# A gated layer's weight pieces, last normalisation, token splits and last product rearranged, in a three-layer kernel

**Profiler page.** The page is one execution under the profiler, slowest core; times in us unless marked ns, Lnnn a source line. Parts: engine busy times, 40 slices in busy tenths (PEclk is TensorE's granted clock), DMA queues, the critical chain, the costliest instruction groups (busy, mean ns, idle before and its releaser), DMA issues.

```text
span 1178.4 us, 21093 instructions
## 1 busy us (share of the span) xinstructions
PE 1118.9 (95%) x6762; PEld 984.1 (84%) x6762; DVE 885.2 (75%) x1872; ACT 640.8 (54%) x1344; POOL 564.3 (48%) x524
## 2 busy tenths in 40 slices
PE   5889999999999999999998799999999999999996
PEld 2367777777778888888898799998999999999995
DVE  7988888888956676776775574646878878877878
ACT  7977778777844455555544445453353443443341
POOL 0067777777776453244243144545445454623332
PEclk9999999999999999999998989998999999999999
DMA  7834435262133234444344545264666686577654
GB/s 239 281 100 146 153 106 170 95 192 81 59 83 107 63 109 144 149 142 152 125 143 141 140 121 188 86 224 161 235 264 232 244 328 247 222 270 280 253 220 147
DMA packets 93739, 201.67 MB, mean 171 GB/s; under 512 B 7360, under 2 KB 56672, under 8 KB 89056
## 3 DMA queue, kind: packets, MB, share of 16 engines
q1 hardware_dynamic: 93664, 200.75, 49.5%
HBM read 152.36 MB, written 48.37 MB: 170 GB/s over the span
## 4 chain that ended last, share of the span: by engine, by line
PE 76%; DVE 9%; issue 5%; DMA 4%; ACT 2%; POOL 1%; DVEq 1%; SPq 1%; ACTq 0%; POOLq 0%
PE banks L1281 21%; PE banks L566 7%; PE bank L608 6%; PE bank L592 5%; PE banks L880 4%; PE banks L882 4%; PE banks L881 4%; PE bank L881 4%; PE bank L880 4%; PE bank L882 4%; PE bank L1332 3%; PE bank L1334 3%; PE bank L1333 3%; DMA down_store<-piece 3%; PE bank L614 2%
## 5 line engine op out<-in xcount | busy, mean ns | idle before, releaser
L1281 PE MATMUL banks<-w_rest,w_head 128*128 128x384 f32 x1368 | 264.0, 336 | 1.0 <-DVE elements L1296 0.9
L1281 PEld LDWEIGHTS banks<-w_rest,w_head 128*128 128x128 f32 x1368 | 240.9, 189 | 2.2 <-DVE elements L1296 2.0
L1380 POOL TENSOR_TENSOR w_rest<-elements,w_rest 128x384 fp32r<-128x384 f32 x126 | 129.5, 1041 | 224.3 <-ACT w_rest L1375 224.2
L1668 POOL TENSOR_TENSOR product<-raw_qk,product 128x512 fp32r<-128x512 f32 (+1 forms) x80 | 99.1, 1239 | 243.5 <-ACT product L1543 243.2
L1290 ACT ACTIVATE w_raw<-banks 128x384 f32<-128x384 f32 x144 | 70.5, 491 | 204.6 <-PE banks L1281 202.3
L1348 DVE TENSOR_TENSOR X<-X,bank 128x384 f32<-128x384 f32 x248 | 126.9, 549 | 45.3 <-PE bank L1334 44.5
L1593 DVE TENSOR_TENSOR raw_qk<-raw_qk 128x512 f32<-128x512 f32 (+1 forms) x80 | 96.6, 1208 | 84.4 <-ACT raw_qk L1033 84.3
L713 DVE CUSTOM_DVE_ANT_0 probs<-banks,bias 128x576 f32<-128x576 f32 (+1 forms) x160 | 119.6, 748 | 15.5 <-PE banks L566 7.2
L661 ACT ACTIVATE probs<-probs,by_row 128x576 f32<-128x576 f32 (+1 forms) x160 | 123.3, 771 | 10.1 <-DVE by_row L713 8.8
L675 ACT ACTIVATE probs_t<-bank 128x512 f32<-128x512 f32 (+1 forms) x160 | 87.3, 546 | 48.0 <-PE bank L592 48.0
L472 POOL TENSOR_SCALAR probs<-probs,by_row 128x576 f32<-128x576 f32 (+1 forms) x80 | 60.0, 750 | 109.6 <-PE banks L566 64.6
(11 more groups left out here) (151 smaller groups left out, 2654.7 us busy)
## 6 DMA issues: line engine op xcount, KB each, us to landing
w_head<-up_store SPq DMA_DIRECT2D x36, 1792.0 KB, 7.3
up_store<-piece SPq DMA_DIRECT2D x72, 256.0 KB, 2.3
raw_qk<-in_qk SPq DMA_DIRECT2D x30, 576.0 KB, 3.8
x_high<-down_store SPq DMA_DIRECT2D x18, 896.0 KB, 9.0
x_low<-down_store SPq DMA_DIRECT2D x18, 896.0 KB, 8.2
bias_scratch<-bias_stage SPq DMA_DIRECT2D x36, 288.0 KB, 3.2
bias<-bias_scratch SPq DMA_DIRECT2D x32, 288.0 KB, 3.3
down_store<-piece SPq DMA_DIRECT2D x36, 256.0 KB, 2.9
```

The costliest lines, as they stand in the source:

```text
L1281: last = self.nc.tensor.matmul(out, self.up_ring[v % 2][:, low_weight, at:at + P], self.tokens(v // (2 * NF2), i)[low_token][:, k, :], sta ...
L1380: eng.tensor_tensor(low, self.place_of_s(q, i), high.bitcast(F32), ALU.subtract).then_inc(self.s_low, 1)
L1668: pool.tensor_tensor(gl[f % 2][:, 0:n], g[:, 0:n], gh[f % 2][:, 0:n].bitcast(F32), ALU.subtract).then_inc(g_split, 1)
```

**Starting point.**

- time, median of 3: 1183.12 us (1181.3 to 1183.5)
- profiled execution: 1180.17 us, its span 1178.4 us, granted clock 0.987
- busy, share of the span: PE 95%, PE weight load 84%, DVE 75%, ACT 54%, POOL 48%
- chain that ended last: PE 76%, DVE 9%, issue 5%, DMA 4%, ACT 2%
- DMA: 201.67 MB, mean 171 GB/s

**Reference program.**

```python
x = _attn_ref(...)                       # (2304, 512)
h = x @ w_in                             # (2304, 2048)
x = (h * np.cos(h)) @ w_out              # (2304, 512)
rms = np.sqrt(np.mean(x * x, axis=-1, keepdims=True) + 1e-06)
xn = x / rms * rms_g
g = xn @ w_gate                          # (2304, 1536)
val = xn @ w_val
return (g * (1.0 / (1.0 + np.exp(-g))) * val @ w_out2).astype(np.float32)
```

**Modification.** It has four parts. The stage of a piece: the narrow piece of each unit gets a third buffer, and the three wide ones of a unit take turns in the two others; one more narrow piece (the fourth block of the last down unit) is split and stored to `corner_store`. The last tile's norm: the last down sums of the cosine layer are no longer parted around unit 2, and the mean, the spread and the keeping steps stand up to one unit earlier; the early token operations of the later passes stand one slot later, and GpSimd's last low part of a slot stands before them. The token splits: each low part is taken in two instructions of one half. The last slot: its down product is taken directly (8 outputs of 6 matmuls, 48 matmuls) in place of two Strassen sets (14 products of 3, 42 matmuls), with 4 high and 4 low parts for 7 and 7, 8 adds for 16, and no sums. It reads both rings of down weights and the corner, and waits for all three before its first matmul. The corner's load stands behind the two last down loads in the queue.

```diff
@@ -64,7 +64,8 @@
 DCOLS = WOPS * P
...
 PARTS = 4
-PIECES = (UP_UNITS + DOWN_UNITS) * PARTS
+PIECES = (UP_UNITS + DOWN_UNITS) * PARTS + 1
+WIDE_PARTS = (0, 2, 3)
 CHUNKS_A_UNIT = 3
@@ -1048,6 +1049,7 @@
 SUM_OF = {2: 1, 3: 2, 4: 4, 6: 3}
...
 LOW_ORDER = (0, 5, 2, 1, 3, 6, 4)
+LAST_ORDER = (0, 2, 1, 3)
 ALL_SETS = 2 * PASSES * NF2
...
@@ -1109,7 +1115,7 @@
-        self.stage = [sb(ctx, f"piece{i}", [P, 2, UNIT], F32R) for i in range(2)]
+        self.stage = [sb(ctx, f"piece{i}", [P, 2, UNIT if i < 2 else HALF * P], F32R) for i in range(3)]
         self.unit_sums = sb(ctx, "unit_sums", [P, 4, HALF * P], F32)
@@ -1152,39 +1158,55 @@
     def piece(self, n):
         sums = self.unit_sums[:, :, :].rearrange("p s m -> p (s m)")
+        if n == PIECES - 1:
+            return self.raw[:, 1, 0:HALF * P], 0, HALF * P
         return ((self.raw[:, 0, :], 0, UNIT), (self.raw[:, 1, HALF * P:UNIT], UNIT, HALF * P),
                 (sums[:, 0:UNIT], 3 * HALF * P, UNIT), (sums[:, UNIT:2 * UNIT], 5 * HALF * P, UNIT))[n % PARTS]
+
+    def stage_of(self, n):
+
+        k, part = divmod(n, PARTS)
+        if n == PIECES - 1 or part == 1:
+            return 2, k
+        m = len(WIDE_PARTS) * k + WIDE_PARTS.index(part)
+        return m % 2, m // 2
...
         source, _, wide = self.piece(n)
-        if part < 2:
+        ring, before = self.stage_of(n)
+        if n == PIECES - 1:
+            act.wait_ge(self.raw_in, 32 * k)
+        elif part < 2:
             act.wait_ge(self.raw_in, 32 * (k + 1))
...
             act.wait_ge(self.summed, 4 * k + part + 1)
-        if n >= 2:
-            act.wait_ge(self.piece_stored[n % 2], 32 * (n // 2))
-        act.activation(self.stage[n % 2][:, 0, 0:wide], source, ACT.Copy).then_inc(self.piece_high, 1)
+        if before > 0:
+            act.wait_ge(self.piece_stored[ring], 32 * before)
+        act.activation(self.stage[ring][:, 0, 0:wide], source, ACT.Copy).then_inc(self.piece_high, 1)
...
         source, _, wide = self.piece(n)
-        stage = self.stage[n % 2]
+        stage = self.stage[self.stage_of(n)[0]]
         dve.wait_ge(self.piece_high, n + 1)
...
-        k, stage = n // PARTS, self.stage[n % 2]
+        k, ring = n // PARTS, self.stage_of(n)[0]
+        stage = self.stage[ring]
         _, at, wide = self.piece(n)
...
         for part in range(2):
-            if k < UP_UNITS:
+            source = stage[:, part, 0:wide].bitcast(F32)
+            if n == PIECES - 1:
+                out = self.corner_store.rearrange("p (a c) -> p a c", a=2)[:, part, :]
+            elif k < UP_UNITS:
                 out = self.up_store[k, :, :].rearrange("p (a c) -> p a c", a=2)[:, part, at:at + wide]
-                source = stage[:, part, 0:wide].bitcast(F32)
             else:
...
                 source = stage[:, :, 0:wide].bitcast(F32).rearrange("p a (o b m) -> p a o b m", b=2, m=P)[:, :, :, part, :]
-            sp.dma_start(out, source).then_inc(self.piece_stored[n % 2], 16)
+            sp.dma_start(out, source).then_inc(self.piece_stored[ring], 16)
...
@@ -1247,7 +1269,9 @@
     def token_low(self, eng, r, i):
...
         high, low = self.tokens(r, i)
-        eng.tensor_tensor(low, self.place(r, i), high.bitcast(F32), ALU.subtract).then_inc(self.token_lows[i], 1)
+        for k in range(HALF):
+            eng.tensor_tensor(low[:, k, :], self.place(r, i)[:, k, :], high[:, k, :].bitcast(F32), ALU.subtract
+                              ).then_inc(self.token_lows[i], 1)
...
@@ -1347,6 +1371,57 @@
             dve.wait_ge(self.kept, len(KEEPS) * n + earlier[-1] + 1 if earlier else len(KEEPS) * (n - 1))
...
+    def last_weight(self, d, c, part):
+
+        b, op = d % 2, ((0, 1), (None, 2))[d // 2][c]
+        if op is None:
+            return self.corner[:, part, b * P:(b + 1) * P]
+        return self.down_ring[b][:, part, op * P:(op + 1) * P]
+
+    def last_bank(self, i):
+
+        bank = (1, 0, 3, 2)[i % 4]
+        return (self.up_banks if i >= 4 else self.down_banks)[bank], len(KEEPS) * (ALL_SETS - 4 + i // 4) + (4, 6, 7, 8)[i % 4]
+
+    def last_set(self, pe, i):
+
+        t, d = divmod(i, KC)
+        bank, kept = self.last_bank(i)
+        if d == 0:
+            pe.wait_ge(self.s_low, TOPS * (PASSES * NF2 - 1) + 2 * (t + 1))
+        if i == 0:
+            pe.wait_ge(self.corner_in, 16)
+            for b in range(2):
+                pe.wait_ge(self.down_in[b], 16 * PASSES * NF2)
+        pe.wait_ge(self.kept, kept)
+        out = bank[:, 0:TN]
+        for c in range(2):
+            high, low = (self.last_weight(d, c, part) for part in range(2))
+            gh, gl = (self.g[:, 1, 2 * c + t, part, :] for part in range(2))
+            self.nc.tensor.matmul(out, high, gh, start=c == 0, stop=False)
+            self.nc.tensor.matmul(out, high, gl, start=False, stop=False)
+            last = self.nc.tensor.matmul(out, low, gh, start=False, stop=c == 1)
+        last.then_inc(self.set_done, 1)
+
+    def last_keep(self, dve, i):
+        t, d = divmod(i, KC)
+        out = self.X3[:, d, self.columns(PASSES - 1, t)]
+        dve.wait_ge(self.set_done, TOPS * (ALL_SETS - 2) + i + 1)
+        dve.wait_ge(self.kept, len(KEEPS) * (ALL_SETS - 2))
+        dve.tensor_tensor(out, out, self.last_bank(i)[0][:, 0:TN], ALU.add).then_inc(self.kept, 1)
+
+    def last_high(self, act, j):
+        q, i = PASSES * NF2 - 1, LAST_ORDER[j]
+        act.wait_ge(self.s_ready, 4 * q + j + 1)
+        act.wait_ge(self.set_done, 2 * TOPS * (q - 1))
+        act.activation(self.g[:, 1, i, 0, :], self.h[1][i], ACT.Copy).then_inc(self.s_high, 1)
+
+    def last_low(self, pool, j):
+        q, i = PASSES * NF2 - 1, LAST_ORDER[j]
+        pool.wait_ge(self.s_high, TOPS * q + j + 1)
+        pool.tensor_tensor(self.g[:, 1, i, 1, :], self.h[1][i], self.g[:, 1, i, 0, :].bitcast(F32), ALU.subtract
+                           ).then_inc(self.s_low, 1)
+
     def s_sum(self, eng, q, i):
@@ -1429,7 +1504,7 @@
         k, phase = divmod((t - 1) * C1 + f, CHUNKS_A_UNIT)
...
             return None, ()
-        return k, ((0, 1), (2,), (3,))[phase]
+        return k, ((0, 1), (2,), (3,) if k + 1 < UP_UNITS + DOWN_UNITS else (3, 4))[phase]
@@ -1460,8 +1535,9 @@
                 second.load_raw(sp, k + 1)
...
                 second.store_piece(sp, PARTS * k + part)
-        for stored in second.piece_stored:
-            sp.wait_ge(stored, 32 * (PIECES // 2))
+        second.store_piece(sp, PIECES - 1)
+        for stored, pieces in zip(second.piece_stored, (27, 27, 19)):
+            sp.wait_ge(stored, 32 * pieces)
         sp.wait_ge(down_done, (T - 1) * DOWNS + HEAD // 2)
@@ -1478,11 +1554,11 @@
                 pe.wait_ge(g_ready, t * C1 + (f + 1 - h_back[f]))
...
-        def down(t, f, first, n, sums=range(KC)):
+        def down(t, f, first, n):
             if first:
...
             pe.wait_ge(g_split, t * C1 + (f + 1))
-            for d in sums:
+            for d in range(KC):
                 if f == 0 and not first:
@@ -1528,10 +1604,9 @@
         down(T - 1, C1 - 2, False, NT_LAST)
...
             second.product(pe, 1, i)
-        down(T - 1, C1 - 1, False, NT_LAST, range(0, KC // 2))
+        down(T - 1, C1 - 1, False, NT_LAST)
         for i in range(TOPS):
             second.product(pe, 2, i)
-        down(T - 1, C1 - 1, False, NT_LAST, range(KC // 2, KC))
@@ -1727,8 +1802,8 @@
         r = q // NF2 + 1
...
-    EARLY_OPS = {1: (0,), 2: (1,), 3: (2,)}
-    EARLY_SUMS = {2: (0, 1), 3: (2,), 4: (3,)}
+    EARLY_OPS = {2: (0,), 3: (1,), 4: (2,)}
+    EARLY_SUMS = {3: (0, 1), 4: (2,), 5: (3,)}
@@ -1746,14 +1821,14 @@
                              ).then_inc(second.out_stored, 16)
...
             second.load_down(sp, n)
-        r = PASSES - 1
-        for n in range(UNITS - 2, UNITS):
-            for j in (3, 5, 6, 7):
-                _, half, t, _ = KEEPS[j]
-                sp.wait_ge(second.kept, len(KEEPS) * n + j + 1)
-                sp.dma_start(out[:, half * HALF + n % 2, second.columns(r, t)], second.X3[:, half * HALF + n % 2, second.columns(r, t)]
-                             ).then_inc(second.out_stored, 16)
-        sp.wait_ge(second.out_stored, 16 * (PASSES - 1 + 2 * 4))
+        sp.wait_ge(second.multiplied, TOPS * (UNITS - 1))
+        sp.dma_start(second.corner.bitcast(F32), second.corner_store.rearrange("p (a c) -> p a c", a=2)).then_inc(second.corner_in, 16)
+        for i in range(2 * KC):
+            t, d = divmod(i, KC)
+            columns = second.columns(PASSES - 1, t)
+            sp.wait_ge(second.kept, len(KEEPS) * (ALL_SETS - 2) + i + 1)
+            sp.dma_start(out[:, d, columns], second.X3[:, d, columns]).then_inc(second.out_stored, 16)
+        sp.wait_ge(second.out_stored, 16 * (PASSES - 1 + 2 * KC))
@@ -1761,16 +1836,16 @@
             n = v - 4
...
                 second.product(pe, v, i)
+                if v == 3 and i == 3:
+                    norm.means(pe, LAST, NT_LAST)
                 if n < 0:
...
```

(65 more changed lines are left out.)

**Outcome.** The kernel now needs 1.2% less time.

| | before | after |
|---|---|---|
| time, median | 1182.21 us | 1168.3 us (1166.87 to 1168.71) |
| ratio, 95% interval | | 0.9884 (0.9862 to 0.9905) |
| span of the profiled execution | 1178.4 us | 1166.4 us |
| granted clock | 0.987 | 0.990 |

The change is faster by 13.9 us, or 1.2%. Four marks that are the same work in both traces cut the spans into stretches: the first matmul of the gated layer's second unit, that of its sixth unit, and in the last sets the matmul behind the wait of 2.24 us. Every number of the table is a difference of two starts of the traces (or the span's end).

A forecast was written before the change was run, and what follows sets the result against it. TensorE was taken as the bound over most of the kernel, and waits through the pieces' stores while the six down units are prepared. 19 + 5 - 3 = 21 us won gave 1162 us, range 1154 to 1173.

The forecast's parts named there:

- the third stage buffer: Down units' preparation in the cosine layer: no wide piece waits for a store younger than two chunks; 19 us won.
- The norm one unit ahead: Before the first down set: the 2.9 us wait and 2.5 us of slower matmuls behind it end; 5 us won.
- the splits in halves: Token low parts taken in two instructions: claimed to cost nothing that TensorE sees; no us in the sum.
- The end: Last slot's direct product: 6 more matmuls, late loads, about 5 us idle, against 1.7 us saved; 3 us lost.
- the restart at the lower clock: Last slot, after TensorE's idle of about 5 us: it may restart at the lower clock; no size of its own.
- The strongest contrary case: Down units' chunks bound by ScalarE and VectorE, stage gives nothing; tail costs 7 us, norm wins 3; 1187 us; slower 0.04.

**Why the prediction was right, and where its sum was off.**

The forecast was 1162 us with a range of 1154 to 1173, from 19 us won in the cosine layer, 5 us won at the last tile's norm and 3 us lost at the end. The time fell by 13.9 us to 1168.3 us, inside the range, and the main mechanism was as described; the sum was 7 us too hopeful.

**The main cause of the result: the third stage buffer.** While the six down units of weights were prepared, ScalarE couldn't refill a stage buffer until its store had landed, and the cosine of the chunk stood behind that wait in ScalarE's order. The forecast took 19 us for a store that may be two chunks old and not one. With the third buffer alone the kernel took 1162.0 us for 1180.7, 18.6 us less, and the same work in the trace ended 20.1 us earlier; ScalarE's wait for stores from 620 to 710 us fell from 40.5 to 11.6 us. The mechanism held, but the close agreement of the size is in part luck. The forecast took the distance of two stores (5.5 us a chunk), less 24 matmuls at the spacing where nothing holds them (4.2 us), times 15 chunks, 20.5 us, and cut it to 19. In the kernel after a chunk took 4.5 us, not 4.2, and those 15 chunks gave 15.1 us; one late store, 5.80 us to landing in place of 2.9 and followed by 4.93 us without work on TensorE, is the largest wait left in them. Another 3.0 us came from the chunks before them, beside the last up units, which the forecast had left out: there ScalarE's waits for stores (11.1 us from 589 to 623 us) went as well.

**The norm one unit ahead.** Five us were forecast from a wait of 2.9 us and the matmuls behind it at the lower level. The traces show 4.7 us over that stretch, and no wait there. With the third buffer, the norm ahead and the split in halves, and the two losing parts (the later token operations, the direct product) put back, the kernel took 1158.3 us, 3.8 us under the third buffer alone by the ratios, so the gain stays. The traces of those two put 2.7 us of it in the norm's stretch. Part of the difference to 4.7 is the clock: the old code with the same wait of 2.9 us was followed by 18 matmuls at 0.32 us in the kernel before and by 9 with the third buffer alone, so this stretch took 44.3 us in the one and 42.9 in the other. The gain is known to within about 2 us.

**The pass boundaries, the step that failed.** The forecast said that the splits in halves cost nothing that TensorE sees, and gave no term to the early token operations that stand one slot later. The first half is right: with whole low parts the ratio was 0.9885, with halves 0.9884. The second was an omission of 5 us or more. The later slot moves a token sum of 1.84 us into the slot before a pass boundary, ahead of the four token low parts on GpSimd. VectorE's sums then waited 2.49 us for GpSimd's first low part of the products, TensorE's waits at a boundary went from 2.2 to 3.2 us, and its clock was granted at 0.88 over the 10 us from 870 us, where 12 matmuls took 3.58 us in place of 2.24. In the traces the stretch with both boundaries grew by 7.8 us. With those operations put back in their old slots the kernel took 1162.2 us, 5.1 us less than with the whole change by the ratios, VectorE's wait was 0.55 us, TensorE's waits at a boundary were 1.4 us, and the clock stayed at 1.00.

**The end.** The forecast took 3 us lost; the traces show 4.7. The direct product starts only when the last down load and the corner's load behind it have landed: TensorE stood idle for 5.43 us, and 14 matmuls came 0.32 us apart, which is the lower level of its clock, before they were at 0.17 us again. With the old scheme put back the kernel took 1163.8 us and the last stretch 22.0 us for 25.6. Without the loads (the last tokens then come out of other weights) it took 1160.2 us, 7.1 us less than the whole change, and the last stretch 17.8 us. So the direct product, with 6 more matmuls but 8 adds fewer and no sums, is the shorter one by 3.2 us, and the price is that its weights come late. The forecast's own parts (1 us for 6 matmuls, 5 us idle, 1.7 us saved on sums and adds) add up to 4.3 us lost, of which it took 3, and that 4.3 is near the measured 4.7 is luck: the late loads cost 7.9 us and not 5, since the restart at the lower clock was called possible and not counted (14 matmuls at 0.15 us more are 2.1 us), and the product saved 3.2 us and not 0.7.

On that restart: the Trainium skill, page "TensorE: Matmul & The Clock Gate", section "Part 1: The HAM clock gate", has two levels, 1.2 and 2.4 GHz, and says that an idle TensorE falls to the lower one. The trace agrees: 0.32 and 0.17 us for the same matmul of 384 columns, after 5.43 us with nothing to do, while a wait of 2.24 us at 1140.78 us was followed by the fast spacing. Another of 2.21 us, with the third buffer alone, was followed by the slow one.

**The strongest contrary case**, that the chunk's own chain through ScalarE and VectorE is the bound and the third buffer gives nothing, is out: with the third buffer alone the kernel was 18.6 us faster, and in the kernel after a chunk took 4.5 us in place of 5.5. That chunk still isn't down to its 4.2 us of matmuls.

**What to carry to other kernels.**

When a store's landing stands in an engine's order before its next useful step, count how many steps of the loop old that store is; here one more buffer, for the smallest piece alone, made it two steps (chunks) old in place of one and took ScalarE's wait from 40.5 to 11.6 us. Before moving small operations "one slot later", look at what that slot has already: an engine that is 48% busy over the span was the last to finish at a pass boundary. And a product that needs all its weights at once must be weighed with the landing of its last load, not by its matmuls.

**What the runs showed of the hardware.**

- VectorE's four products (128x384, f32) took 2.78 us with little beside them (at 1131.78 us of the kernel before) but 6.63 us beside GpSimd's subtractions of 128x768, and 5.11 us beside those of 128x384. The Trainium skill, page "GPSIMD Engine Reference", section "1. Specifications", says that GpSimd's access to the on-chip memory is shared with VectorE, with contention for instructions of two inputs there. The traces agree: these have two. Why the shorter instructions disturb less was not tried.
- The length of a wait alone didn't tell whether TensorE's lower clock would follow. The same wait of 2.21 us at a pass boundary was followed by a granted clock of 1.00 three times (twice in the kernel before, once with the third buffer alone) and by 0.83 once (third buffer alone, first boundary); a wait of 3.0 us (low parts in one instruction) once by 1.00 and once by 0.83. The waits of 0.69, 1.94 and 0.54 us close together were followed by the lower clock at all six boundaries of the three traces that have them, those of 0.84 and 0.54 us at none of four. Differences of one to two microseconds between two single traces can come from this alone.
- In the kernel after, three stores of 256 KB that were issued right behind a raw load of 2 x 256 KB in one queue took 3.56, 4.12 and 5.80 us to landing, where the median of all such stores was 2.9. During the last of them, from 650 to 655 us, the DMA engines' share was 0.99.
